# Two tiles of expert 0 listed before the attention ends, in a kernel of banded attention and two routed mixtures

## The edit

While the last batch is in the attention, the logits of batches 0 to 2 are complete: 18 tiles of rows. The changed kernel picks from them the rows of expert 0 in eight small parts on VectorE (`preview`, in slots 3 to 7) and two groups of products on TensorE (`preview_count`, `preview_rows`), and so lists the first 256 of them as two tiles. GpSimd gathers tile 0 during the attention (from batches 0 to 2 only, with a semaphore `attended` that now has two steps), tile 1 when tile 0 is turned. Should expert 0 have fewer than 256 such rows, `pads` counts the missing ones as taken. The first two tiles then run in written-out code, placed between the parts of the first routing; the loop over expert 0's tiles begins at tile 2, and an expert that comes first has at least three tiles. The number of slots for tiles, MAXT, goes from 32 to 33. The second mixture's first two tiles are written out too, behind its routing, with `take_values` now after tile 1's x_low. The PSUM regions of the routing move to banks that tiles don't use, the clearing of bank 2 is dropped, and SBUF is laid out anew. The diff, cut to its core:

```diff
-MAXT = 32
+MAXT = 33
+EARLY = 2
+ET = 18
@@ banded_attention, sync
             for p in range(H // 2):
+                sp.wait_ge(s.x_stored[p], 16 * (B - 1))
+            sp.sem_inc(s.attended, 1)
+            for p in range(H // 2):
                 store(B - 1, p)
@@ banded_attention, tensor, slot: behind weigh_v(g % H, range(0, 2))
+                if last and h == 4:
+                    preview_count(t, s, pe)
+                if last and h == 7:
+                    preview_rows(t, s, pe)
@@ banded_attention, vector, slot
                 if has_g:
                     move_pT(b, g, 1)
+                if last and h == 5:
+                    preview(t, s, dve, 2)
+                if last and h == 6:
+                    preview(t, s, dve, 4)
+                if last and h == 7:
+                    preview(t, s, dve, 6)
...
                     bias(b, h, 5)
+                if last and h == 4:
+                    preview(t, s, dve, 1)
+                if last and h == 7:
+                    preview(t, s, dve, 7)
                 if has_g:
                     move_pT(b, g, 2)
+                if last and h == 3:
+                    preview(t, s, dve, 0)
+                if last and h == 5:
+                    preview(t, s, dve, 3)
+                if last and h == 6:
+                    preview(t, s, dve, 5)
@@ new
+def preview(t, s, dve, part):
+    lg, c = t.logits[:, 0:ET, :], t.e_col
...
+    if part in (4, 5, 6):
+        i0, i1 = (part - 4) * ET // 3, (part - 3) * ET // 3
+        dve.tensor_tensor(t.e_ob[:, i0:i1, :], t.iota_row[:, :].unsqueeze(1).to_broadcast([P, i1 - i0, P]),
+                          c[:, 4, i0:i1].unsqueeze(2).to_broadcast([P, i1 - i0, P]), ALU.is_equal)\
+           .then_inc(s.early_placed, 1)
+    if part == 7:
+        dve.wait_ge(s.early_summed, 2)
+        dve.tensor_reduce(t.e_rows[:, :], t.ps_e[:, 40:40 + 2 * EARLY].rearrange("p (j g) -> p j g", g=2),
+                          axis=AX.X, op=ALU.add).then_inc(s.early_chain, 1)
+        dve.wait_ge(s.early_chain, 14)
+        dve.tensor_copy(t.e_idx[:, :], t.e_rows[:, :]).then_inc(s.early_listed, 1)
+def preview_rows(t, s, pe):
+    pe.wait_ge(s.early_placed, 3)
+    for i in range(ET):
+        last = pe.matmul(t.ps_e[:, 40:40 + 2 * EARLY], t.e_ob[:, i, :], t.e_val[:, i, :, :].rearrange("p j g -> p (j g)"),
+                         start=i == 0, stop=i == ET - 1)
+    last.then_inc(s.early_summed, 1)
@@ mixture, gpsimd
+        if known:
+            pool.sem_inc(st.src_picked, known)
+            pool.wait_ge(s.early_listed, 1)
+            pool.wait_ge(s.attended, 1)
+            fetch(t.e_idx[:, 0:1], src[0:ET * P, :])
...
+            pool.wait_ge(st.x_turned, 1)
+            fetch(t.e_idx[:, 1:2], src[0:ET * P, :])
@@ mixture, tensor
+        if known:
+            turn_x(0)
+            count(pe)
+            up(0, 0, here)
+            turn_x(1)
+            turn_h(0)
+            up(1, 0, here, range(0, 1))
+            table_rows(pe)
+            up(1, 0, here, range(1, 2))
+        else:
+            count(pe)
+            table_rows(pe)
+            turn_x(0)
+            up(0, 0, here)
+            sum_values(pe)
+            turn_x(1)
+            turn_h(0)
+            up(1, 0, here)
+        down(1, 0, here)
+        turn_x(2)
+        turn_h(1)
+        if known:
+            sum_values(pe)
@@ mixture, scalar
+        if known:
+            x_high(0)
+            exps(act)
+            relu(0)
+            x_high(1)
+            place_some(act)
+            h_high(0)
+            spread_gate2(act, t, s)
...
+        relu(1)
+        x_high(2)
+        h_high(1)
@@ mixture, vector
-        dve.memset(t.PS[:, 2, :], 0.0).then_inc(st.zeroed, 1)
...
+        choose(dve)
+        if known:
+            x_low(0)
+            number(dve)
+            x_low(1)
+            place(dve)
+            h_low(0)
+            list_rows(dve)
...
+        x_low(2)
+        if known:
+            h_low(1)
+            take_values(dve)
+        dve.wait_ge(s.listed, LISTS * (layer + 1))
+        gate_y(1)
```

407 lines of the change are left out of this document (243 added, 164 removed).

## The computation

```python
# attention: 4 batches, 8 heads, 768 positions, head width 64
scores = scale * q @ k.T - slope[h] * dist       # keep: 8 global keys, 96 local ones
a = softmax(where(keep, scores, -1e9)); attn = a @ v
x = attn as 3072 rows of 512                     # row = batch * 768 + position
# mixture 1: 8 experts, one per row
e = argmax(x @ w_gate);  gate = softmax(x @ w_gate)[e]
x = gate * (relu(x @ w1[e]) @ w2[e])             # w1 512x1024, w2 1024x512
# mixture 2: the same, with logits = x @ w_gate2 + modality_bias[modality_id]
```

## The kernel as it stood

| | us |
|---|---|
| median of 3 runs (1032.39 to 1035.69) | 1033.46 |
| the profiled execution | 1033.37 |
| its span | 1031.7 |
| TensorE products busy | 959.7 (93%) |
| TensorE weight loads busy | 813.7 (79%) |
| VectorE busy | 612.9 (59%) |
| ScalarE busy | 390.3 (38%) |
| GpSimd busy | 188.3 (18%) |

### Its profile

One profiled execution on the slowest core, in us unless ns is written; L12 is line 12 of the kernel. 1 busy time (PEld: TensorE's weight loads), 2 busy tenths in 40 slices (PEclk: granted clock), 3 DMA queues, 4 the chain that ended last, 5 costly groups with the idle time before them and its releaser, 6 DMA issues.

```text
span 1031.7 us, 18718 instructions
## 1 busy us (share of the span) xinstructions
PE 959.7 (93%) x5357; PEld 813.7 (79%) x5358; DVE 612.9 (59%) x1619; ACT 390.3 (38%) x721; POOL 188.3 (18%) x264
## 2 busy tenths in 40 slices
PE   5999999999469999999999999639999999999995
PEld 4999999998457888888888888527888888888884
DVE  5666666566579878897896969694222225222222
ACT  4556555554262425333352434143222224222231
POOL 2003910000031111221221211012112112111210
PEclk9999999999679999999999999859999999999998
DMA  9978975521333333452442515014111115111110
GB/s 169 174 149 220 248 148 106 116 60 31 99 112 133 123 122 122 147 182 81 170 169 75 194 60 203 21 44 172 41 41 41 43 48 184 52 41 41 41 51 9
DMA packets 138522, 110.43 MB, mean 107 GB/s; under 512 B 101887, under 2 KB 114223, under 8 KB 138352
## 3 DMA queue, kind: packets, MB, share of 16 engines
q1 hardware_dynamic: 125952, 74.46, 27.2%
q0 software_dynamic: 11040, 35.42, 10.4%
q10 hardware_dynamic: 1488, 0.04, 0.1%
HBM read 87.36 MB, written 23.33 MB: 107 GB/s over the span
## 4 chain that ended last, share of the span: by engine, by line
PE 88%; DVE 6%; issue 3%; ACT 1%; DMA 1%; DVEq 0%; SPq 0%; POOL 0%; ACTq 0%; POOLq 0%
PE PS L1138 28%; PE PS L1158 28%; PE PS L356 8%; PE PS L334 8%; PE PS L1146 4%; PE PS L344 4%; PE PS L291 2%; PE PS L1127 2%; PE PS L320 2%; PE PS L311 1%; DVE W L1284 1%; DMA k_rows<-in_k_dram 1%; DVE products L1295 0%; PE PS L1171 0%; DVE val_first L878 0%
## 5 line engine op out<-in xcount | busy, mean ns | idle before, releaser
L1138 PE MATMUL PS<-W,xT_high 128*128 (+1 forms) x880 | 278.9, 398 | 6.0 <-DVE xT_low L1275 6.0
L1158 PE MATMUL PS<-W,hT_high 128*128 (+1 forms) x848 | 271.0, 401 | 0.0
L1138 PEld LDWEIGHTS PS<-W,xT_high 128*128 128x128 f32 x880 | 162.5, 190 | 38.5 <-DVE xT_low L1275 4.0
L1158 PEld LDWEIGHTS PS<-W,hT_high 128*128 128x128 f32 x848 | 155.4, 188 | 33.8
L1138 PE MATMUL PS<-W,xT_low 128*128 (+1 forms) x440 | 173.2, 394 | 0.0
L1158 PE MATMUL PS<-W,hT_low 128*128 (+1 forms) x424 | 167.7, 396 | 0.0
L1256 ACT ACTIVATE hT_high<-PS 128x512 fp32r<-128x512 f32 x110 | 59.8, 596 | 283.9 <-PE PS L1146 283.9
L1295 DVE CUSTOM_DVE_ANT_0 products<-y,gate_columns 128x512 f32<-128x512 f32 x236 | 148.5, 684 | 0.0
L1252 ACT ACTIVATE h<-PS 128x512 f32<-128x512 f32 x110 | 65.6, 597 | 175.9 <-PE PS L1138 175.9
L539 ACT ACTIVATE pbuf<-biased_scores,nmax 128x256 f32<-128x256 f32 (+1 forms) x192 | 87.3, 488 | 105.2 <-DVE nmax L425 103.9
L1303 DVE TENSOR_SCALAR y<-PS,gate 128x512 f32<-128x512 f32 x57 | 42.8, 751 | 138.9 <-PE PS L1158 131.1
(11 more groups left out here) (216 smaller groups left out, 1099.0 us busy)
## 6 DMA issues: line engine op xcount, KB each, us to landing
stage<-in_moe_w_dram SPq DMA_DIRECT2D x80, 512.0 KB, 4.9
mixed<-y POOLq DMA_DIRECT2D x30, 256.0 KB, 2.4
q_rows<-in_q_dram SPq DMA_DIRECT2D x32, 192.0 KB, 4.2
k_rows<-in_k_dram SPq DMA_DIRECT2D x32, 192.0 KB, 4.1
v_rows<-in_v_dram SPq DMA_DIRECT2D x32, 192.0 KB
attended<-x_rows SPq DMA_DIRECT2D x16, 384.0 KB, 3.3
v_before<-in_v_dram SPq DMA_DIRECT2D x32, 150.0 KB
stage<-in_moe_w_dram POOLq DMA_DIRECT2D x8, 512.0 KB, 9.2
```

Source lines behind the costliest of these rows:

```text
L1138: last = pe.matmul(t.PS[:, f, :], lhs[:, c, :], t.W[:, bass.ds(w + part, 512)], start=c == 0 and n == 0, stop=c == KD - 1 and n == 2)
L1158: last = pe.matmul(t.PS[:, 2, :], lhs[:, c, :], t.W[:, bass.ds(off + (c * D + part), D)], start=c == 0 and n == 0, stop=c == KF - 1 and n ...
```

## Timing with the edit

The kernel now needs 1.1% less time.

The changed kernel took 1022.26 us in the median of 4 runs (1021.92 to 1022.77), the kernel before, beside it, 1032.93 (1031.79 to 1035.69). The ratio is 0.9893, with a 95% interval of 0.9873 to 0.9914. Predicted were 1021, between 1016 and 1028, and faster by over 0.3% with a chance of 0.93.

The account below looks back on a forecast made before the run. TensorE was taken as the bound, with a 45.0 us hole between attention and first mixture. Gains of 11.3 there and 0.9 in the second mixture, 12.2 us off 1033.37, gave 1021 us, range 1016 to 1028.

Parts of the forecast that it names:

- What bounds the kernel: TensorE's chain, with a 45.0 us hole between attention and first mixture; up of tile 2 to start 11.3 us earlier.
- Tail of the attention: Last batch's slots 3 to 7: the early list's pieces delay the attention's end by 3.3 us, bounds 0.5 and 6.
- rival D: Attention's end: TensorE's clock falls earlier, putting 4.87 us of work at the lower level; 1026 us, chance 0.13.
- The jump: TensorE leaving the attention over the general attention's code: 1.4 us before the first turn, between 0 and 2.9.
- Up of tile 0: First mixture's first up: starts at 280.6 when x_low is there, takes 8.3 us, partly at lower clock, ends 288.9.
- Tile 1 and the sums: First mixture's seam: row sums 1.4, value sums 1.8, loads 0.5 us, other work covered; up of tile 2 at 307.0.
- Tiles 2 and 3: First mixture, expert 1's weight split falling into two tiles in a row: counted as 0 us, up to 3.
- Rival C: First mixture's tiles 2 and 3: VectorE becomes the bound, with 3 us of wait; 1024 us, chance 0.18.
- Second mixture: Its routing and first tiles: longer lists against dropped PSUM clearing and earlier x_low of tile 1; net gain 0.9 us.
- E: TensorE's clock stays low through the whole seam between attention and first mixture, slower than before; 1039.6 us, chance 0.04.
- B: Attention's end and seam: jump hidden, clock rises early in first up, pieces partly absorbed; two give 1016 us, chance 0.2.
- F: Seam before the first mixture stays as long: early rows late, x_low holds up the numbering; near 1033 us, chance 0.03.

## Afterwards

### Why the prediction was right, and where it was not

**What bounds the kernel**, the chain and the 45.0 us hole, held: up of tile 2 came 10.70 earlier, 11.3 were predicted.

**Tail of the attention**: 3.3 predicted, 4.01 measured. The pieces alone were smaller: slot 4 cost 0.65 (0.6 predicted; its two scores are 8.73 apart instead of 8.08), but 0.37 of it was made up again before slot 7 (250.50 to 253.75 is 3.25, where 249.58 to 253.20 was 3.62), which the prediction had ruled out. Slot 7 cost 1.85 (2.4 predicted), because I priced the 18 products at the lower clock's 0.063 each and they took 0.026; part 7 cost 0.1, not 0.35. And 0.2 lay between the two executions ahead of any piece (229.97 for 229.76). In all, the product at 257.84 moved by 2.5. The other 1.5 is the lower clock: it fell at the same instant as before, 266, and the 2.5 us of delayed work then ran at half speed. The sum had no term for this. That is the mechanism of rival D in part, though not its trigger: the experiment with the piece moved out of the way shows that the fall doesn't need the new wait, and its instant varies by over 3 us between executions.

**The jump**: 1.4 predicted, 1.58 measured (1.40 to 1.92 over the runs without filling). What it is can be seen. The row of TensorE's branch in the profile after (duration in ns, then start in us; PEldq is TensorE's sequencer):

```profile
L618 PEldq COMPARE_BRANCH  x1: 3534/3534/3534, 275.3 to 275.3; - x1
```

The branch begins 2.0 us ahead of the end of the last product and takes 3.53 (3.33 to 3.86 in the twelve variants), and what shows as idle is the part that no product covers. A fetch of instructions on queue q8 starts at 276.3, one us behind the branch's start; in the kernel before, with the branch at 271.25, one starts at 272.3. The Trainium skill's rule on taken branches (Runtime: NRT & Kernel Launch, Instruction fetch mechanics) agrees with it in kind; that the whole 2.9 would fall due, which I weighed by that rule, is not so, since the sequencer runs ahead of the products. The run with long products behind the attention shows the same from the other side: its branch takes 3.73, and 0.33 of it is idle.

**Up of tile 0**: predicted from 280.6 to 288.9, measured 281.45 to 289.44, that is 8.0 for 8.3. The nearest row, the same product after the same kind of wait, was the right one to take, and the run with the order undone shows that the cost goes to what comes first.

**Tile 1 and the sums**: each piece stands where it was put, but the 24 row sums cost 0.74 and not 1.4, the value sums 1.9 for 1.8, the loads 0.84 for 0.5. The covers held, and held with the row sums 2.8 us later.

**Tiles 2 and 3**: 0, as predicted; a tile takes 12.37 (12.39 before). Rival C did not occur: VectorE's x_low in these tiles waits for ScalarE.

**Second mixture**: 0.9 predicted for it. From the count of its routing to up of tile 2 it was 1.08 (0.78 + 1.20 - 0.90), so the sum was right and its terms were not: the first contains 0.48 of the clearing of PSUM and some 0.6 of a cast that met a clear, less 0.25 of longer lists; the second is 0.4 by the order, 0.8 by VectorE's register loads; and the turn behind down, which I had not costed, gave 0.9 back.

**What I did not see**: 1.10 less ahead of the second routing, mainly because eight products there took 1.11 instead of 1.88, at 2.4 instead of 1.2 GHz. Over the runs of the changed kernel these products took 1.06 to 1.87, so this is chance of the execution. 1.0 less in the loops, a tile taking 12.37 for 12.39; the new layout of SBUF may do it, which no run shows. And 3.3 more behind the last scaling of y. That last is the same in the changed kernel and all twelve variants (13.8) and 10.5 in the kernel before; GpSimd's last scatter is issued 1.64 behind it instead of 3.09, and then the span runs 12.1 on instead of 7.4. The count of columns, the fill and the order have no part in it. What does is open; no run tells it. What the forecast counted came to 11.8 us (10.70 + 1.08) of its 12.2; these three add 1.2 net, and 1033.37 - 11.8 + 1.2 is the 1022.8 of the profiled execution. That three terms I had not counted, each of 1 to 3 us, nearly cancel is luck. So is the sum of the second mixture, whose terms were wrong one by one.

Rivals: E, the clock low through the whole seam, did not occur; it rose at 286.5 and stayed, over waits of 0.55. The Trainium skill's case of small idles that make the clock swing (TensorE: Matmul & The Clock Gate, A second HAM failure mode: psum-queue depth-cycling) is not met by waits of this size here. In the run with fewer fills it did fall again within a wait of 2.02. B did not occur, though 0.37 of the attention's pieces was absorbed; F did not occur.

### What to carry to other kernels

Work that waits for a list can start before the list is complete, if its first part can't be changed by what is missing; but the early data were worth nothing here until the products and one small operation of VectorE stood ahead of the routing's steps on each engine's queue. In both seams the first up ran at the lower clock. Products without use brought these ups from 8.0 and 8.1 to 5.5 us where they left no gap above 0.4 us between them and the up; where gaps of 2.02 and 1.27 were left, the clock fell again and the ups took 6.3 and 7.2. Such products must end when the real work is ready: in the run with fewer of them the last two held it back by 0.85 us. And when something gets faster ahead of a jump or of register loads, look at which engine's sequencer is the last to be ready.

### What the runs showed of the hardware

- A down of 24 products takes 5.60 us in the kernel with 33 columns and 5.51 in the one with 32, with the same instructions and the clock at 2.4 GHz: with all tiles 3.8 us in this kernel. The cause is open; 64 bytes more in front of h didn't change it.
- Small casts of VectorE beside clears on GpSimd took 0.32 to 0.80 us instead of 0.18, one of them 0.18 all the same; operations with two operands did not lengthen.
- The fall of TensorE's clock in one and the same stretch of work came at 264.9 to 268.3 in different executions, whether or not a wait of 1.2 us stood ahead of it.
- A jump over code cost VectorE 3.30 to 3.99 us of standing (4.8 and 5.3 from its last operation to the next, where no product held it up). TensorE's branch took 3.33 to 3.86, of which 1.40 to 1.92 stood behind its products; long queued products cover the rest but for 0.1 to 0.3, and take as long themselves.
